# A three-block attention and expert kernel: split background transfers, zero rows on two queues, another order at the first head and at the gates

## The diff under test

Background transfers: the first expert's two matrices are loaded in eight 0.5 MB pieces, one in each of stages 1 to 8, cast in eight pieces in stages 6 to 13, and their low parts made in stages 11 to 18 (before 9 to 12 and 16 to 19). The next expert's first matrix comes in four pieces in stages 20 to 23. The zeros behind all experts' rows are written as seven 256 KB transfers in stages 9 to 15 and no longer as one of 1.8 MB in stage 2.

First head: `tau` is loaded first; the embedding and the first k go through ScalarE's queue; DVE makes all four high and low parts of head 0 and GpSimd begins with head 1. The embedding's rows are scaled by tensor_tensor and no longer by tensor_scalar, and its transposes on TensorE stand one stage later.

Boundary: the eight writes of zeros are divided between SyncE and ScalarE; ScalarE takes the last batch's squares before the block's end; the warm-up there has 42 matmuls and no longer 26. In the expert block the root, the exponential, the gates and the places come behind parts of slots 0 and 1, and the four small transfers of gates and places at the end.

```diff
+    LOADS = {1 + j: divmod(j, 4) for j in range(8)}
+    CASTS = {6 + j: divmod(j, 4) for j in range(8)}
+    SPLITS = {11 + j: divmod(j, 4) for j in range(8)}
+    NEXT = {20 + j: j for j in range(4)}
...
+    def zero_tails(eng, of):
+        eng.wait_ge(s_tail, 1)
+        for e in of:
+            at = eng.value_load(tail_row[0:1, e:e + 1], min_val=0, max_val=E * CAP - P)
+            eng.dma_start(xs_dram[bass.ds(at, P), :].rearrange("p (h d) -> p h d", h=2),
+                          zeros[:, :].unsqueeze(1).to_broadcast([P, 2, DM // 2])).then_inc(s_zero, 16)
+    def q_split(n):
+        return (s_qlo, n) if n else (s_h0, 3)
+    def k_split(n):
+        return (s_klo, n) if n else (s_h0, 4)
...
         def _(sp):
-            for h in range(2):
-                load_twice(sp, q_in[h], q_h, h, s_qin[h])
-                load_twice(sp, k_in[h], k_h, h, s_kin[h])
-                if h == 0:
-                    sp.dma_start(tau_b[:, :], tau.partition_broadcast(P)).then_inc(s_tau, 16)
-            sp.dma_start(emb_sb[:, :], emb).then_inc(s_emb, 16)
+            sp.dma_start(tau_b[:, :], tau.partition_broadcast(P)).then_inc(s_tau, 16)
+            load_twice(sp, q_in[0], q_h, 0, s_qin[0])
+            load_twice(sp, q_in[1], q_h, 1, s_qin[1])
+            load_twice(sp, k_in[1], k_h, 1, s_kin[1])
...
-                if i == 4:
-                    sp.dma_start(first[0] ... w1[0] ...).then_inc(s_e0, 16)
-                    sp.dma_start(first[1] ... w2[0] ...).then_inc(s_e0, 16)
-                if i == 2:
-                    sp.wait_ge(s_con, CONSTS)
-                    sp.dma_start(xs_dram[E * CAP:E * CAP + (E - 1) * P, :] ...).then_inc(s_zero, 16)
+                if i in LOADS:
+                    u, c = LOADS[i]
+                    w = slice(c * PART, (c + 1) * PART)
+                    src = (w1[0] ... [:, c:c + 1, :] if u == 0 else w2[0] ... [:, 2 * c:2 * c + 2, :])
+                    sp.dma_start(first[u][:, w] ..., src).then_inc(s_e0[u], 16)
+                if 9 <= i < 9 + E - 1:
+                    at = E * CAP + (i - 9) * P
+                    sp.wait_ge(s_con, CONSTS)
+                    sp.dma_start(xs_dram[at:at + P, :] ..., zeros ...).then_inc(s_zero, 16)
...
+            zero_tails(sp, range(0, E, 2))
+            sp.wait_ge(s_zero, 16 * (2 * E - 1))
...
-            warm_up(nc, sc_ps[0][:, 0:BANK], unit(0), 26)
+            warm_up(nc, sc_ps[0][:, 0:BANK], unit(0), 42)
...
         def _(act):
-            act.wait_ge(s_cst, SCALES)
-            k_hi(0)
+            act.dma_start(emb_sb[:, :], emb).then_inc(s_emb, 16)
+            load_twice(act, k_in[0], k_h, 0, s_kin[0])
+            act.preload_act_table_set("sqrt_and_others")
...
             stages(step)
+            for c in range(CH):
+                sum_squares(nc, act, rt, XF, XR, square, B - 1, c)
+            zero_tails(act, range(1, E, 2))
...
         def _(dve):
+            dve.wait_ge(s_qin[0], 32)
+            nc.vector.tensor_scalar(qhh[0][:, 0:S], q_in[0][:, :], scq[:, :], None, ALU.mult).then_inc(s_h0, 1)
+            dve.wait_ge(s_kin[0], 32)
+            nc.vector.tensor_scalar(khl[0][:, :], k_in[0][:, :], sck[:, :], None, ALU.mult).then_inc(s_h0, 1)
+            dve.wait_ge(s_h0, 2)
+            nc.vector.tensor_tensor(qll[0][0:D, 0:S], q_in[0][0:D, :], qhh[0][0:D, 0:S].bitcast(F32),
+                                    ALU.subtract).then_inc(s_h0, 1)
+            nc.vector.tensor_tensor(khl[0][D:P, :], k_in[0][D:P, :], khl[0][D:P, :].bitcast(F32),
+                                    ALU.subtract).then_inc(s_h0, 1)
...
-                nc.vector.tensor_scalar(en_sb[:, 0:DM], emb_sb[:, :], es[:, 5:6], None, ALU.mult).then_inc(s_en, 1)
+                nc.vector.tensor_tensor(en_sb[:, 0:DM], emb_sb[:, :], es[:, 5:6].to_broadcast([E, DM]),
+                                        ALU.mult).then_inc(s_en, 1)
...
         def _(pool):
-                if i == 7:
-                    pool.wait_ge(s_e0, 32)
-                    for u in range(2):
-                        pool.dma_start(unit(2 * u), first[u][:, :]).then_inc(rt.s_cast[u], 16)
-                if i == 20:
-                    pool.dma_start(raw[0] ..., w1[1] ...).then_inc(rt.s_raw[0], 16)
+                if i in CASTS:
+                    u, c = CASTS[i]
+                    w = slice(c * PART, (c + 1) * PART)
+                    pool.wait_ge(s_e0[u], 64)
+                    pool.dma_start(unit(2 * u)[:, w], first[u][:, w]).then_inc(rt.s_cast[u], 16)
+                if i in NEXT:
+                    c = NEXT[i]
+                    pool.dma_start(raw[0][:, c * F1:(c + 1) * F1],
+                                   w1[1].rearrange("(kc p) f -> p kc f", p=P)[:, c, :]).then_inc(rt.s_raw[0], 16)
...
-            for n in range(1):
-                q_hi(n)
-                q_lo(n)
-                k_lo(n)
```

In the expert block:

```diff
         def _(act):
-            for c in range(CH):
-                sum_squares(nc, act, rt, XF, XR, square, B - 1, c)
-            act.wait_ge(rt.s_sq, B * CH)
-            nc.scalar.activation(nrm ..., ACT.Sqrt).then_inc(s_nrm, 1)
-            act.wait_ge(s_lgs, 1)
-            nc.scalar.activation(exs ..., ACT.Exp).then_inc(s_exp, 1)
...
             x_hi(1)
             h_hi(0)
+            act.wait_ge(rt.s_sq, B * CH)
+            nc.scalar.activation(nrm ..., ACT.Sqrt).then_inc(s_nrm, 1)
...
             slot(1, 1)
+            act.wait_ge(s_lgs, 1)
+            nc.scalar.activation(exs ..., ACT.Exp).then_inc(s_exp, 1)
             slot(2, 0)
...
         def _(dve):
-            gates()
...
             x_lo(1)
             h_lo(0)
+            rows_and_logits()
...
-            with dve.Fori(1, SLOTS - 1) as s:
+            slot(1)
+            gates()
+            with dve.Fori(2, SLOTS - 1) as s:
                 slot(s)
```

More of the change, by code:

```diff
@@ L186, in attention @@
     s_es = sem("s_es")
+    s_h0 = sem("s_h0")
     s_en = sem("s_en")
@@ L223, in attention @@
     s_dr = sem("s_dr")
-    s_e0 = sem("s_e0")
+    s_e0 = [sem(f"s_e0{i}") for i in range(2)]
     s_tail = sem("s_tail")
@@ L234, in attention @@
     X_OPS = 2
+    PART = QUARTER // 4
+    LOADS = {1 + j: divmod(j, 4) for j in range(8)}
+    CASTS = {6 + j: divmod(j, 4) for j in range(8)}
+    SPLITS = {11 + j: divmod(j, 4) for j in range(8)}
+    NEXT = {20 + j: j for j in range(4)}
     CHUNKS = CH * HEADS
@@ L277, in next_q_k @@
                 if live(n):
-                    sp.wait_ge(s_qlo, n - 1)
+                    sp.wait_ge(*q_split(n - 2))
                     load_twice(sp, q_in[n % 2], q_h, n, s_qin[n % 2])
-                    sp.wait_ge(s_klo, n - 1)
+                    sp.wait_ge(*k_split(n - 2))
                     load_twice(sp, k_in[n % 2], k_h, n, s_kin[n % 2])
@@ L288, in step @@
                     load_v(sp, v1[i % 2], i, s_vin[i % 2])
-                if i == 4:
[L290 to L293, removed]
-                if i == 2:
+                if i in LOADS:
+                    u, c = LOADS[i]
+                    w = slice(c * PART, (c + 1) * PART)
+                    src = (w1[0].rearrange("(kc p) f -> p kc f", p=P)[:, c:c + 1, :] if u == 0 else
+                           w2[0].rearrange("(kc p) d -> p kc d", p=P)[:, 2 * c:2 * c + 2, :])
+                    sp.dma_start(first[u][:, w].rearrange("p (kc f) -> p kc f", f=F1 if u == 0 else DM),
+                                 src).then_inc(s_e0[u], 16)
+                if 9 <= i < 9 + E - 1:
+                    at = E * CAP + (i - 9) * P
                     sp.wait_ge(s_con, CONSTS)
-                    sp.dma_start(xs_dram[E * CAP:E * CAP + (E - 1) * P, :].rearrange("(p s) (h d) -> p (s h) d", p=P, h=2),
-                                 zeros[:, :].unsqueeze(1).to_broadcast([P, 2 * (E - 1), DM // 2])).then_inc(s_zero, 16)
+                    sp.dma_start(xs_dram[at:at + P, :].rearrange("p (h d) -> p h d", h=2),
+                                 zeros[:, :].unsqueeze(1).to_broadcast([P, 2, DM // 2])).then_inc(s_zero, 16)
             next_q_k(-2)
             stages(step)
[L303 to L308, removed]
+            zero_tails(sp, range(0, E, 2))
+            sp.wait_ge(s_zero, 16 * (2 * E - 1))
         @block.tensor
@@ L316, in scores @@
                 if c == 0:
-                    pe.wait_ge(s_qlo, n + 1)
-                    pe.wait_ge(s_klo, n + 1)
+                    pe.wait_ge(*q_split(n))
+                    pe.wait_ge(*k_split(n))
                 if g == 0:
@@ L426, in step @@
                         out_T(i - 2)
+                    if i == 1 and k == 1:
+                        emb_T()
                     if k == 2:
@@ L432, in step @@
                         values(i - 1, (2, 3))
-                if i == 0:
-                    emb_T()
             pe.wait_ge(s_pad, 1)
@@ L529, in _ @@
             act.preload_act_table_set("exp_and_others")
+            act.wait_ge(s_cst, SCALES)
             stages(step)
+            for c in range(CH):
```

(62 more changed lines are left out.)

## What the kernel has to compute

```python
def _attn_ref(q, k, v, tau):                      # 4 batches, 8 heads, 576 rows, head size 64
    scores = (1.0 / np.sqrt(q.shape[-1])) * np.matmul(q, k.transpose(0, 1, 3, 2))
    thresh = np.max(scores, axis=-1, keepdims=True) - tau
    scores = np.where(scores >= thresh, scores, -1000000000.0)
    scores = scores - np.max(scores, axis=-1, keepdims=True)
    attn = np.exp(scores)
    attn = attn / (np.sum(attn, axis=-1, keepdims=True) + 1e-09)
    return np.matmul(attn, v)

def _moe_ref(x, expert_emb, tau, w1, w2):         # x 2304 x 512, 8 experts, w1 512 x 1024, w2 1024 x 512
    xn = x / (np.linalg.norm(x, axis=-1, keepdims=True) + 1e-06)
    en = expert_emb / (np.linalg.norm(expert_emb, axis=-1, keepdims=True) + 1e-06)
    logits = xn @ en.T / tau
    expert_idx = np.argmax(logits, axis=1)
    probs = np.exp(logits - logits.max(-1, keepdims=True))
    probs /= probs.sum(-1, keepdims=True) + 1e-09
    gate_w = probs[np.arange(N), expert_idx]
    for e in range(E):
        mask = expert_idx == e
        h = np.maximum(x[mask] @ w1[e], 0.0)
        out[mask] = gate_w[mask, None] * (h @ w2[e])
    return out

def _moe2_ref(x, w_in, w_out):                    # w_in 512 x 2048, w_out 2048 x 512
    h = x @ w_in
    g = np.maximum(h, 0.0) + np.log1p(np.exp(-np.abs(h)))
    return g @ w_out
```

## Baseline

| | before |
|---|---|
| median of 3 runs | 1147.25 us |
| the profiled execution | 1146.91 us, its span 1145.2 us |
| busy, TensorE (PE) | 1079.3 us, 94% |
| busy, DVE / ScalarE (ACT) / GpSimd (POOL) | 600.3 / 555.5 / 521.8 us |
| first score matmul | 12.16 us |
| first matmul of the expert block, warm-up aside | 382.15 us |

### Profiler output for the unedited kernel

One profiled execution on the slowest core, in us unless ns is written; L12 is line 12 of the kernel. 1 busy time (PEld: TensorE's weight loads), 2 busy tenths in 40 slices (PEclk: granted clock), 3 DMA queues, 4 the chain that ended last, 5 costly groups with the idle time before them and its releaser, 6 DMA issues. The chain is left out here.

```text
span 1145.2 us, 18078 instructions
## 1 busy us (share of the span) xinstructions
PE 1079.3 (94%) x5747; PEld 849.1 (74%) x5748; DVE 600.3 (52%) x1222; ACT 555.5 (49%) x997; POOL 521.8 (46%) x496
## 2 busy tenths in 40 slices
PE   4988999989997599999999997899999999999997
PEld 3766777767775488888888886688788788788886
DVE  5866887878883212122121212755655555565564
ACT  4765788778782322222122223645445445454454
POOL 7555687776652164467445753123132223222221
PEclk9998999999998799999999999899999999999999
DMA  3475233253212756866786674000100010010010
GB/s 109 143 220 184 73 116 83 74 167 94 73 58 78 270 208 187 312 233 239 268 326 237 246 251 158 17 19 19 38 10 29 1 46 18 9 37 19 1 38 19
DMA packets 59936, 135.32 MB, mean 118 GB/s; under 512 B 24280, under 2 KB 28120, under 8 KB 57056
## 3 DMA queue, kind: packets, MB, share of 16 engines
q0 software_dynamic: 14496, 84.94, 21.3%
q1 hardware_dynamic: 45376, 49.58, 14.3%
HBM read 76.83 MB, written 19.92 MB: 84 GB/s over the span
## 5 line engine op out<-in xcount | busy, mean ns | idle before, releaser
L1368 POOL TENSOR_TENSOR gl<-rc,gh 128x512 fp32r<-128x512 f32 (+1 forms) x80 | 92.9, 1181 | 300.5 <-ACT gh L1496 300.5
L988 POOL TENSOR_TENSOR ring<-raw,ring 128x1024 f32 (+1 forms) x64 | 151.1, 2390 | 47.6 <-DMA ring<-raw 47.5
L564 DVE TENSOR_REDUCE nmx<-sc_ps 128x1 f32<-128x576 f32 x160 | 120.5, 753 | 61.3 <-PE sc_ps L327 60.3
L451 ACT ACTIVATE ering<-sc_ps,nmx 128x576 f32<-128x576 f32 x160 | 117.8, 736 | 11.9 <-DVE nmx L564 11.8
L1399 PE MATMUL c_h<-c_xT,ring 128*128 128x512 f32 (+2 forms) x320 | 120.6, 377 | 3.1 <-DVE c_xT L1520 3.1
L1546 DVE TENSOR_SCALAR rc<-c_h 128x512 f32<-128x512 f32 (+1 forms) x80 | 51.0, 637 | 137.1 <-ACT ea L1483 135.3
L326 PE MATMUL sc_ps<-khl,qhh 128*128 128x288 f32 x320 | 107.7, 351 | 14.1 <-POOL khl L775 12.2
L1400 PE MATMUL c_h<-c_xT,ring 128*128 128x512 f32 (+2 forms) x320 | 120.8, 377 | 0.0
L462 ACT ACTIVATE pT<-t_ps 128x512 f32<-128x512 f32 (+1 forms) x160 | 90.1, 563 | 62.0 <-PE t_ps L344 59.3
L376 PE MATMUL o_ps<-pT,v 128*64 128x320 f32 (+1 forms) x640 | 109.1, 455 | 11.3 <-DMA v<-in_v_dram 9.8
L1401 PE MATMUL c_h<-c_xT,ring 128*128 128x512 f32 (+2 forms) x320 | 119.5, 373 | 0.0
(11 more groups left out here) (201 smaller groups left out, 2311.6 us busy)
## 6 DMA issues: line engine op xcount, KB each, us to landing
ring<-raw POOLq DMA_DIRECT2D x16, 2048.0 KB, 10.2
raw<-in_moe_w_dram POOLq DMA_DIRECT2D x14, 2048.0 KB, 9.6
q_in<-in_q_dram SPq DMA_DIRECT2D x64, 144.0 KB, 2.8
k_in<-in_k_dram SPq DMA_DIRECT2D x64, 144.0 KB, 2.8
xs<-rows_in SPq DMA_DIRECT2D x25, 256.0 KB, 4.1
slots_out<-ys SPq DMA_DIRECT2D x25, 256.0 KB, 4.4
v<-in_v_dram SPq DMA_DIRECT2D x32, 128.0 KB, 2.6
first<-in_moe_w_dram SPq DMA_DIRECT2D x2, 2048.0 KB, 11.0
```

The costliest lines, as they stand in the source:

```text
L451: nc.scalar.activation(flat(ering[g % 2]), halves(sc_ps[g % NS]), ACT.Exp, bias=nmx[:, g % 4, 0:1]).then_inc(s_e, 1)
L564: nc.vector.reduce_max(nmx[:, at, 0:1], halves(sc_ps[g % NS]), AX_XY, negate=True).then_inc(s_max, 1)
L988: ins = nc.gpsimd.tensor_tensor(ring[:, bass.ds(side, 1), 2 * u + 1, w].rearrange("p o w -> p (o w)"), raw[u][:, w], ring[:, bass.ds(side, ...
```

## Measured

Faster: a run takes 1.6% less time than it did.

The changed kernel takes 1129.75 us (median of 4 runs, 1127.32 to 1132.71) against 1147.55 us (4 runs, 1146.99 to 1149.39): ratio 0.984, 95% interval 0.982 to 0.9859. It is 17.8 us faster, where 26 were forecast. The profiled execution took 1131.41 us, its span 1129.7 us, 15.5 us less than before's span.

What follows compares the result with a forecast made beforehand. The prediction took TensorE to bound the kernel, its idle time and lowered clock paid in full. The terms 12 + 5.5 + 4.6 + 2.9 + 1 summed to 26 us, giving 1121 us, 8 in 10 within 1114 to 1130.

Steps and rivals of the forecast that it cites:

- Transfers: Attention block: 2 MB background transfers cost 14 us in TensorE's waits for v and lowered clock; 0.5 MB pieces win 12 us.
- took 2 us off for the pieces: Attention block: 14 us put on the 2 MB transfers, of which 12 us were taken as won with 0.5 MB pieces.
- the strongest danger: Stages with a piece each delay v, q or k, or GpSimd's split, cast and scatter hold up heads: 31 us lost.
- First head: Start of attention: four shorter DVE operations replace GpSimd's three, 4 us; embedding's scaling another 1 to 2; together 5.5 us.
- Barrier between the first two blocks: End of attention block: with four zero writes on each queue the barrier opens at about 373.3 us, not 378: 4.6 us.
- Gates out of the way, and the clock: Behind the barrier: TensorE's 4.6 us wait for DVE loses 2.9; a shorter pause may save 1 to 2 of clock.
- The gates' work fits the later idle: Expert block: the gates' work fits the later idle of 5 us per slot on DVE and ScalarE.

## Afterwards

### Why the prediction was right in direction and too high in size

The change made the kernel 17.8 us faster (1147.55 to 1129.75 us, ratio 0.984, interval 0.982 to 0.9859); forecast were 26 us, 1121 us with a range of 1114 to 1130. The time lies just inside the range.

The main cause of the measured outcome is that the background transfers come in pieces. With the transfers alone put back as they were the kernel took 1143.48 us, 0.4% below the kernel before and not 1.6%, and TensorE waited 11.6 us for v where it waits 3.9 in the changed kernel. Size and stage of the transfers were put back together; what each gives is open.

Term by term:

- **Transfers: forecast 12 us, measured 9.9 in the two traces** (6.8 at head 5, 4.6 at head 7, 2.3 at heads 18 to 21, less 3.8 at heads 9 to 14) and 12 to 14 with the transfers alone put back. The mechanism was right: transfers of 2 MB delay the 128 KB of v, TensorE stands idle and then runs at a lower clock. The prediction took 2 us off for the pieces; they cost 3.8 in the profiled execution. Most of that was the thing it named as the strongest danger, GpSimd with low part, cast and scatter in one stage: with none of GpSimd's low-part subtractions for the first expert in stages 12 to 14 heads 13 and 14 take 19.8 us and not 22.8, and the kernel took 1125.81 us. It happened at an eighth of the feared size (3.8 us, not 31); GpSimd works ahead of TensorE and only three stages were full, which may be why, and wasn't tested.
- **First head: forecast 5.5 us, measured 1.0, and 1.0 to 2.1 in the five traces with this beginning. This is the step that failed.** The prediction took 4 us for DVE's four shorter operations in place of GpSimd's three; the first score matmul came 2.6 us earlier, DVE having waited 0.5 us for k and one of the four having taken 1.19 us beside GpSimd, where the like one before it took 0.75. It then added 1.5 us for an embedding scaling that no longer holds up DVE. It still did: 1.77 us as tensor_tensor, ending 0.55 us behind GpSimd's operation, and with its second part 1.9 us where the kernel before took 1.8. TensorE paused 2.4 us, and its granted clock then stood at 1.2 GHz for 9 us, against 3.5 before; a stretch of matmuls that had taken 2.40 us took 3.95. The prediction had no term for the clock here. With the embedding moved alone the pause only moved, and head 0's output came at 37.2 us against 35.1; with GpSimd's constants earlier as well it came at 32.6, at full clock from 18 us on.
- **Barrier between the first two blocks: forecast 4.6 us, measured 2.9, and 1.6 to 2.9 over seven traces.** The issue of the zero writes was halved as forecast, done at 358.8 us. But the prediction let writes and scatters land as fast as before. With twice the writes at once beside the scatters the zeros landed in 5.5 us and not 2.8, the last scatter in 5.7 and not 3.9, at a DMA share of 1.0, and SyncE waited 5.6 us for the writes and not 1.9.
- **Gates out of the way, and the clock: forecast 2.9 and 1 us, measured 3.6 and 2.5.** TensorE's pause ahead of slot 0 fell from 4.6 to 1.4 us, and slot 0 ran at full clock where it had begun at half. It was not the longer warm-up that did it: with 26 warm-up matmuls in place of 42 slot 0 begins and ends at the same times (within 0.15 us), after an idle time of 6.7 us ahead of the expert block's own warm-up. What is left is the shorter pause, which no run changed alone. It doesn't fix where the clock falls: with the gates' second half one slot later the pause was 1.4 us too, and slot 0 ran at the lower clock for 3.4 us, but the block's warm-up ahead of it at full clock. From the start of the block to the result of slot 0 are 32.1 us before and 25.8 to 26.4 in all seven later traces.
- **"The gates' work fits the later idle": wrong for one operation, 3.9 us in the profiled execution.** By busy time it fits, 1 us in an idle of 5. But the addition of 1e-9 on 128x20 elements ran into GpSimd's four subtractions and took 9.61 us; with the gates' second half one slot later it takes 0.18 us and slot 2 12.64 us and not 16.53. In five other traces the same hold costs 1.1 to 2.3 us, where it ended earlier in the slot and the clock didn't fall behind it. In the kernel before these operations ran at the beginning of the block, where GpSimd computes nothing, and the addition took 0.18 us.

By the saved time of the two profiled executions the terms add up: 9.9 + 1.0 + 2.9 + 3.6 + 2.5 - 3.9 is 16.0, less 0.5 in the last block, 15.5 us. The medians differ by 17.8 us; the executions of the changed kernel spread over 5.4 us, and the profiled one is among the longer.

On the holds the Trainium skill has a rule, in "SBUF — State Buffer", section "Who interferes with whom": "A DVE instruction with two SBUF inputs contends with a GpSimd instruction that reads SBUF", and DVE's `tensor_scalar`, copies and casts do so when they run in a mode that uses both ports. By that rule the embedding's move from tensor_scalar to tensor_tensor could not have freed it, and both of this case's holds agree (1.77 and 9.61 us). The same section lets the first one keep the port for one instruction; here DVE was held through four of GpSimd's in a row, so the measurement goes further than the page.

### What to carry to other kernels

Cut large background transfers so small that the loads which the next stage needs lose less than their slack, and put them into stages where the engine that issues or uses them is not full. When work is moved into idle time, look not only at how long the idle time is but at what the neighbour engine does in it: here a 0.2 us operation of DVE took 9.6 us beside GpSimd. A faster start pays only as far as no pause follows it: here a pause of 2.4 us was paid again by the clock, and most of the lead with it. And before a small term is read from two traces, compare it in several: the first head's gain was 1.0 us in one and 2.1 in another of the same beginning.

### What the runs showed of the hardware that I had not expected

- A DVE operation of 0.18 us on SBUF alone was held for 8.2 to 9.6 us in six traces, each time to the end of a run of four GpSimd subtractions of 2.4 us each. In five it began inside the run; in the changed kernel's it began by the record 0.15 us ahead of it, while GpSimd was issuing a transfer.
- DVE operations with an operand in PSUM were not held: 41 of them began inside such runs in the changed kernel's trace and took 0.69 us each, as outside. So DVE's regular work of the slots isn't touched by these runs.
- Eight writes of 256 KB from two queues landed 5.5 us after issue, beside five scatters, against 2.8 from one queue: halving the issue time won 2.9 us of the forecast 4.6.
- An idle time of 6.7 us in place of 2.7 ahead of the expert block cost nothing; that block's own nine warm-up matmuls and the transposes stood between it and slot 0. In the kernel before, with a pause of 4.6 us right ahead of it, slot 0 took 2.5 us more.
